# Five additions, two weight splits and one subtraction change places in the sine stage of a fused attention and mixer kernel

## The diff under test

Three edits. The additions `finish_x2` number 3 to 7 stood together between the two lows of row 2; now 3 and 4 stand between `find_angles` and `multiply_x` of row 2, and 5 to 7 at the same place in row 3. The first chunk of channel weights is split on GpSimd once 6 halves have been mixed (before: 3), the second once 7 have (before: 5). In every row the low of the first half now stands right behind `multiply_x`, ahead of the low of a later row's x (`tile_to_lo`), which stood before it.

```diff
-CHAN_FROM = 3
+CHAN_FROM = 6
+FINISH_IN = {2: (3, 4), 3: (5, 6, 7)}
...
                     elif chunk >= CHAN:
                         slot = CHAN_AT[chunk - CHAN]
                         pool.wait_ge(h2_done, B * BLOCKS)
-                        pool.wait_ge(z_used, CHAN_FROM + 2 * (chunk - CHAN))
+                        pool.wait_ge(z_used, CHAN_FROM + chunk - CHAN)
...
                     g = b * T + s
                     if g >= 2 and not (b and s == 0):
                         find_angles(g)
+                        for i in FINISH_IN.get(g, ()):
+                            finish_x2(B - 1, i)
                         multiply_x(g)
+                        z_to_lo(g, 0)
                     if g >= 2 and g + 2 < B * T:
                         tile_to_lo(B * T + g + 2)
-                    if g >= 2 and not (b and s == 0):
-                        z_to_lo(g, 0)
-                    if g == 2:
-                        for i in range(3, 2 * KD):
-                            finish_x2(B - 1, i)
                     if g and not (b and s == 0):
                         z_to_lo(g, 1)
```

## What the kernel has to compute

```python
def _moe_ref(x, w_tok1, w_tok2, w_ch1, w_ch2):
    ...
    h2 = np.maximum(u @ w_ch1, 0.0) @ w_ch2
    return (u + h2).astype(np.float32)

def _moe2_ref(x, w_theta, w_tok_r, w_tok_i, w_ch):
    theta = x @ w_theta
    cos_t, sin_t = (np.cos(theta), np.sin(theta))
    zr = x * cos_t
    zi = x * sin_t
    yr = np.einsum('ts,bsd->btd', w_tok_r, zr)
    yi = np.einsum('ts,bsd->btd', w_tok_i, zi)
    y = yr + yi
    u = x + y
    return (u + np.maximum(u @ w_ch, 0.0)).astype(np.float32)
```

## Where the time went without the edit

| what | before |
|---|---|
| time, median of 3 | 496.21 us |
| profiled execution: its time, its span | 497.82 us, 496.0 us |
| PE busy | 487.6 us (98%) |
| VectorE (DVE) busy | 325.8 us (66%) |
| GpSimd (POOL) busy | 267.7 us (54%) |
| ScalarE (ACT) busy | 192.3 us (39%) |
| chain of waits, by engine | PE 87%; DVE 11%; issue 1%; ACT 1%; DMA 1% |
| granted PE clock, mean | 0.996 |
| granted PE clock, 40 slices of 12.4 us | 9 (0.9 or more) in all but the 30th (359.6 to 372.0 us), which has 8 |
| L323 MATMUL bank<-wsplit,zs (mixing z) x576 | 105.0 us busy, mean 342 ns; 2.1 us idle before, all released by DVE zs L1258 |

### Profiler output for the unedited kernel

How to read it: one execution, slowest core, us unless ns; L and a number is a source line. 1 busy time by engine, 2 the same in 40 slices (tenths; PEclk the granted TensorE clock), 3 DMA queues, 4 the chain that set the end, 5 groups by cost and what they waited for, 6 DMA issues and landing times.

```text
span 496.0 us, 8394 instructions
## 1 busy us (share of the span) xinstructions
PE 487.6 (98%) x2917; PEld 445.6 (90%) x2917; DVE 325.8 (66%) x797; ACT 192.3 (39%) x413; POOL 267.7 (54%) x315
## 2 busy tenths in 40 slices
PE   7999999999999999999999999999989999999997
PEld 5999999899999999889999998888878899888897
DVE  7998999569535433399625436798887665655552
ACT  6999898555112121146112214344232321321230
POOL 3575566599798983739798882554930310000040
PEclk9999999999999999999999999999989999999999
DMA  7897675522132232104242242133102211000002
GB/s 239 326 304 242 239 219 147 157 85 84 58 95 85 83 110 85 44 0 128 64 129 85 72 134 72 65 110 125 42 2 60 67 66 64 0 1 0 2 32 96
DMA packets 27083, 49.81 MB, mean 100 GB/s; under 512 B 3360, under 2 KB 17696, under 8 KB 27040
## 3 DMA queue, kind: packets, MB, share of 16 engines
q1 hardware_dynamic: 27040, 49.26, 31.6%
HBM read 39.81 MB, written 3.15 MB: 87 GB/s over the span
## 4 chain that ended last, share of the span: by engine, by line
PE 87%; DVE 11%; issue 1%; ACT 1%; DMA 1%; DVEq 0%
PE bank L323 63%; PE bank L1800 7%; PE bank L1506 5%; PE bank L1536 4%; PE bank L1539 4%; PE bank L1520 2%; PE bank L1518 2%; DVE act_raw L1224 2%; DVE zc L1240 1%; DVE zs L1258 1%; DVE act_raw L1218 1%; DVE za L1234 1%; DVE tile L1202 1%; DVE zb L1253 1%; DMA counts<-both_counts 1%
## 5 line engine op out<-in xcount | busy, mean ns | idle before, releaser
L323 PE MATMUL bank<-wsplit 128*128 128x256 f32 (+2 forms) x816 | 148.8, 338 | 0.0
L323 PEld LDWEIGHTS bank<-wsplit 128*128 128x128 f32 x816 | 134.1, 188 | 13.3
L710 POOL TENSOR_TENSOR wsplit<-wraw,wsplit 128x512 fp32r<-128x512 f32 (+1 forms) x77 | 102.1, 1327 | 41.4 <-ACT wsplit L883 25.5
L323 PE MATMUL bank<-wsplit,zs 128*128 128x512 f32 (+1 forms) x576 | 105.0, 342 | 2.1 <-DVE zs L1258 2.1
L323 PEld LDWEIGHTS bank<-wsplit,zs 128*128 128x128 f32 x576 | 90.9, 191 | 16.7 <-issue 2.5
L778 POOL TENSOR_TENSOR split<-act_raw,split 128x384 fp32r<-128x384 f32 x12 | 12.5, 1079 | 105.5 <-ACT split L1008 105.5
L652 POOL TENSOR_TENSOR wsplit<-qk_raw,wsplit 64x256 fp32r<-64x256 f32 x46 | 38.0, 827 | 33.1 <-DVE wsplit L1051 32.8
L323 PE MATMUL bank<-split,wsplit 128*128 128x384 f32 x276 | 53.8, 339 | 0.4 <-DVE zb L1235 0.3
L704 POOL CAST wsplit<-wraw 128x512 fp32r<-128x512 f32 (+1 forms) x59 | 36.1, 612 | 26.9 <-PE bank L323 17.5
L323 PEld LDWEIGHTS bank<-split,wsplit 128*128 128x128 f32 x276 | 47.3, 188 | 1.1 <-DVE zb L1235 0.5
L1371 DVE SCALAR_TENSOR_TENSOR wsplit<-bank,wsplit 128x384 fp32r<-128x384 f32 x30 | 16.7, 558 | 38.1 <-ACT wsplit L961 26.9
(11 more groups left out here) (126 smaller groups left out, 749.9 us busy)
## 6 DMA issues: line engine op xcount, KB each, us to landing
wraw<-weights SPq DMA_DIRECT2D x28, 512.0 KB, 3.4
qk_raw<-qk SPq DMA_DIRECT2D x23, 528.0 KB, 4.5
wraw<-weights SPq DMA_DIRECT2D x8, 768.0 KB, 4.1
vt<-v SPq DMA_DIRECT2D x10, 520.0 KB, 4.6
xT<-turned SPq DMA_DIRECT2D x64, 48.0 KB, 2.0
out<-act_raw SPq DMA_DIRECT2D x16, 192.0 KB, 1.9
xT<-turned_early SPq DMA_DIRECT2D x16, 96.0 KB, 2.7
xT<-wraw SPq DMA_DIRECT2D x32, 48.0 KB, 2.0
```

What stands on the lines that cost most here:

```text
L323: mm = pe.matmul(dst, lhs(a), rhs(c), start=first and i == 0, stop=last and i == 2, skip_group_check=True)
L710: ins = pool.tensor_tensor(dst[:, cols], src[:, cols], hi[:, cols].bitcast(F32), ALU.subtract)
```

## Timing with the edit

The kernel now needs 0.5% less time.

The changed kernel takes 494.48 us (median of 8 executions, 494.18 to 494.85), the kernel before 496.32 us in the same comparison (median of 8, 496.01 to 498.1). The ratio is 0.995, 95% interval 0.9936 to 0.9964: 1.8 us, or 0.4%, faster. The forecast of 492.8 us had the direction, and its range (492.1 to 495.0) holds the time, but the gain was put at 3.4 us and is 1.8.

The account below looks back on a forecast made before the run. TensorE, busy 98% of the span, was taken as the bound: 496.2 less 3.7 us (stall 2.11 plus clock dip 1.61) gives 492.5, plus 0.3 for what follows makes 492.8 us, 8 times in 10 between 492.1 and 495.0.

Parts of the forecast that it names:

- The stall at row 3 goes whole: Row 3's first low comes at about 357 us, TensorE wants it at 359.5, so its 2.11 us wait disappears.
- A small stall at row 5 in return: Row 5's low is ready within a few tenths of need; 0.3 us added for what follows the split's move.
- The way to it: The moved split stretches VectorE work of rows 3 and 4 by 2 to 3 us and holds up the turning of rows.
- The dip of the clock, 1.61 us, as part of every execution: Behind row 3's wait, 24 matmuls take 6.00 us for 4.39 at a lower clock; this 1.61 us goes too.
- The terms as a simple sum: On VectorE's path to row 3's low: additions 2.29 us, later row's low 1.02, uncrowded products and low; some 5 us together.
- The rival that was named: Row 5's low comes 2 us late, a new stall with dip gives 3.7 us back, further lateness makes 497.5; slower: 0.05.

## Looking back

### Why the prediction was right in direction and twice too large

Main cause of the gain: TensorE, busy 98% of the span, no longer stands for 2.11 us ahead of row 3's first half. It waits 0.37 us at row 5 instead. 2.11 - 0.37 = 1.74 us, and 1.84 us was measured (496.32 to 494.48). That half needs a low, the rest that VectorE subtracts from the product of x and the sines. Two of the three edits took the five additions and another row's low out of VectorE's path to it; the third moved GpSimd's split of the channel weights, beside which VectorE is slow, behind it.

**The stall at row 3 goes whole: right.** It was forecast that the low, at 361.54 us before, would be there at about 357 us; it is there at 357.10. Three additions fit into the wait for sines (1.35 us), the products take 0.69 us each and the low 0.69, as summed (about 0.46 us an addition, 1.3 for both products, 0.7 for the low).

**A small stall at row 5 in return: right.** The moved split stretches row 4's VectorE work (a subtraction of 0.69 us takes 1.77), and row 5's low is late by 0.37 us; 0.3 us was put down. The way to it was off in two points that leave this small: the stretch is 4.1 us and not 2 to 3, all of it in row 4, and the turning of the next batch's rows isn't held up by the split (the last rest ends at 369.59 us, the turning begins at 370.67). Turning those rows in the wait for row 5's sines instead of ahead of its angles removed that stall, and that kernel took 493.65 us.

**The dip of the clock, 1.61 us, as part of every execution: wrong, and nearly the whole of the error.** The forecast counted 2.11 us of stall and 1.61 us of slow matmuls behind it, and took both from the median. The half behind the old stall took 6.00 us for 4.39 in the profiled execution, at a granted clock of 0.57 for some 3 us (behind a wait of 1.90 us without a dip, it takes 4.49, so the dip is 1.5 us of it). That is real but not constant: of 89 executions of the kernel before on three chips, 45 have it by their mean clock (medians of 497.7 us) and 44 don't (496.0 to 496.2). The forecast subtracted a dip from a median that had none. The sign was on the page: the profiled execution took 497.82 us and the median was 496.21, a difference of 1.61 us, the very size of the dip. Taken from the median, the sum would have been 496.2 - 2.1 + 0.4 = 494.5 us. What the change does buy is that the dip is gone: none of the changed kernel's eight executions has it, so its times spread over 0.7 us for 2.1.

Which kind the median of the kernel before falls on is chance: it is 496.32 us over the 8 executions of the comparison, but 497.41, 496.12 and 497.43 over the 29, 29 and 31 of the later groups. By the mean of these 89, 497.0 us, the changed kernel gains 2.5 us, between the measured 1.8 and the forecast 3.4. So the direction is no luck, but that the range of 492.1 to 495.0 us holds the time is in part: its upper side was meant for a longer stall at row 5, and a dip that the median lacks used it up.

**The terms as a simple sum: right in all, wrong one by one.** The forecast added 2.3 us for the additions, 1.0 for the low and some 2 for the split. Alone, the additions made the kernel slower (499.08 us; kernel before, 497.41 in that group with its dips), the low made it slower still (500.38), and only the split helped (495.55). Taken back alone from the changed kernel (494.48), the additions cost the most (498.51), then the split (496.01), and the low little (494.70).

The cause is how VectorE and GpSimd share their way to memory. VectorE operations with operands in SBUF, the on-chip memory of the kernel's tiles, took up to three times as long beside GpSimd's rests (its subtractions for the weights' low parts; three additions with two operands in SBUF took 3.97 us for 1.35; five 5.59 for 2.29; an operation with one, 1.40 for 0.43), while those that read the angles from TensorE's result bank, alone or with one operand from SBUF, kept their 0.69 us. Which engine pays hangs on who starts first. In the kernel before, the third addition started 0.13 us ahead of a GpSimd rest: the additions kept their 2.29 us and the rest took 2.98 us. A subtraction of 0.22 us put in front of them turned that round: additions 5.59 us, rest 1.37, TensorE's wait 4.04 us, time 499.74 us. The Trainium skill, page "SBUF — State Buffer", section "SBUF: two separate sides", calls the port pair that VectorE and GpSimd share "an exclusive lock, not a bandwidth split"; whoever starts first has it for the whole instruction. The traces agree, and 2.98 for 1.30 us shows more: a rest of 1.30 us that ends at 350.96 us was let in at about 349.7, when the additions that were left and the low behind them had all but run (the low ends at 349.81). So it seems that operations issued back to back kept GpSimd out as a row. The three parts of the change keep clear of that lock together. Two additions go where GpSimd is idle (342.5 to 348.3 us), three behind its last token rest (it ends at 352.7), and the channel split, which begins at 359.8, stays out until VectorE has made row 3's lows (358.3). One part of this was tested apart: with the split at its old place, all five additions in row 2's idle slot took 494.85 us without a dip, where two there and three in row 3, beside the split, took 495.88.

**The rival that was named** (row 5 late by 2 us, with a dip, 497.5 us) didn't come. The kernel with the split alone moved came nearest: waits of 0.23 and 1.19 us at rows 4 and 5.

### What to carry to other kernels

Before a slow stretch in a profile goes into a sum, hold the profiled execution's own time against the median: a stall is in every execution, a dip of the clock behind it may be in half of them, and then a median of few executions may hold it or not. An idle slot on VectorE is only worth its length if GpSimd is idle in it too, so place work on SBUF operands by both timelines, and try the parts of such a change together as well as one by one. When the gain of a move comes from order between two engines, leave some tenths of a microsecond between them, or a later edit of 0.2 us can cost 3.

### What the runs showed of the hardware that was not expected

- 0.22 us of extra work on VectorE cost 3.5 us (499.74 us against 496.2 undipped), by turning round who goes first, VectorE or GpSimd: 1.93 us of it is the longer wait of TensorE (4.04 for 2.11), most of the rest the dip, which every one of the 8 executions had (12 matmuls of 2.97 us take 4.40 behind the wait).
- The longest wait of TensorE from row 2 on in each kernel's profiled execution, and how often the mean granted clock fell below 0.998: none from row 3 on, 0 of 6; 0.36 us, 1 of 12; 0.37 us, 0 of 8; 0.74 us, 1 of 12; 0.90 us, 5 of 12; 1.19 us, 1 of 12; 1.81 us, 4 of 12; 1.90 us, 2 of 12; 2.11 us, 45 of 89; 2.84 us, 10 of 12; 3.20 us, 10 of 12; 3.48 us, 10 of 12; 4.04 and 4.17 us, 14 of 14. A usual dip has a mean clock of 0.996 or 0.997 and costs 1.3 to 1.6 us by the medians of most kernels, but 1.0 us in the one with the wait of 0.90 us and 0.6 us in that with 2.84; some executions went to 0.993 (2.9 us more in the kernel before) and 0.990 and were longer still. One of these was profiled, with the low moved alone (mean 0.993): behind its wait of 4.17 us, 12 matmuls took 5.46 us where they take 2.97 elsewhere, so there the deeper dip is a longer one at the same wait.
